# Attention with one shared score square per head, and the own triangles on GpSimd

## The chip, the cores and the metric

The kernel runs on one core of a Trainium2 chip. Its time is device microseconds of one launch. A core has TensorE (matmuls, PE in the profile), VectorE (DVE), ScalarE (ACT), GpSimd (POOL) and SyncE (SP, which issues the DMAs). Each engine works through its own instructions in order; between engines only semaphores order the work.

## The reference

Windowed attention with sinks, then two mixing blocks. Cut to what matters:

```
scores = q @ k.T / sqrt(64)                 # 2 batches, 8 heads, 768 positions
keep   = (key position < 4) | (0 <= query - key < 128)
a      = softmax(where(keep, scores, -1e9))
x      = a @ v                              # then heads side by side: 2 x 768 x 512
h      = relu(x @ w_in);  u, v = halves of h
out1   = (u * (w_spatial @ layernorm(v) + b_spatial)) @ w_out
y      = out1 + (relu(out1.T @ w_tok1) @ w_tok2).T
out    = y + relu(y @ w_ch1) @ w_ch2
```

## The kernel before

The attention works on tiles of 128 queries: NT = 6 per batch, TILES = 12, so 96 heads of work (a head is one tile and one of the 8 heads). The window is 128 long, so the queries of tile i see keys of tile i (the own tile, where the key is not later than the query: a lower triangle) and of tile i-1 (the previous or left-hand tile, where the key is less than 128 back: an upper triangle without its diagonal), and the sinks. `k_hi` and `k_lo` hold, per head, a band of 288 columns: 128 keys of one tile, 32 sink columns, 128 keys of the other. Even tiles have their own keys first, odd ones last. Each fp32 operand is split into a high and a low part.

The loops of all engines run over the same steps n = 0 to 119. In step n (n < 96) head n is scored, and older heads are moved on:

- TensorE: `score(n)` (lines 965 and 966, two matmuls into one of two banks), a share of the next stage (`first_quarters`, lines 950 to 952), `turn_pair(m)` in step 2m+3 (line 989: the transposes of the probabilities of heads 2m and 2m+1, in groups of four heads also `turn_sinks`, line 997), the rest of the share, `values(m)` in step 2m+5 (line 1023, and line 1031 for the sinks), and once per tile `turn_x` (line 1005). The order is written out by hand: TensorE does not go on past `values(m)` before the transposed probabilities are there.
- VectorE: `mask_scores(n)` (line 780: adds the mask and takes the smallest score), the copy of the odd pairs from PSUM (`pair_out`, line 788), `x_out`, `x_low`, `q_low`, and the moments and normalisation of the next stage.
- ScalarE: `exps(n)` (line 611), `sinks_gather` (line 619, steps with n % 4 == 0), the copy of the even pairs (line 627), `sinks_out`, `x_high`, `q_high` (line 586, n % 4 == 1), `weight_high` and `first_out`.
- GpSimd: `k_prepare` in steps with n % 4 == 0, for the group of four heads scored four steps later (line 515 makes `k_hi`, line 517 `k_lo`; only the first two groups' `k_hi` are made by ScalarE, line 579), `low_weight`, and for the next stage `root` and `split_vn` (lines 543, 548, 550), which fall in steps with n % 4 == 0 too, behind `k_prepare`: `split_vn` in 32, 40, 44, 52, 60, 68, 76, 84, 92, `root` in 28, 36, 40, 48, 56, 64, 72, 80, 88.
- SyncE loads q, k and v of coming groups, each when its buffer is free (`k_ready`, `q_ready`, `valued`).

A tile that is not the first of its batch has two 128x128 blocks per head, so a pair of heads takes four transposes and eight value matmuls. A masked entry gets 1e9 added to the negated score, and its exponential is 0.

Of the kernel before, what the change touches and what calls it, by code (L numbers as in the profile page):

```python
# [17 lines left out]
U32 = mybir.dt.uint32  # L19
# [110 lines left out]
MASK_FIRST, MASK_SECOND, MASK_EVEN, MASK_ODD = 0, P, P + BAND, P + 2 * BAND  # L130
MASK_COLS = P + 3 * BAND


def width(t):
    return P if t % NT == 0 else BAND


def mask_at(t):
    i = t % NT
    return MASK_FIRST if i == 0 else MASK_SECOND if i == 1 else MASK_ODD if i % 2 else MASK_EVEN  # L140


def blocks(t):

    i = t % NT
    own = (0 if i % 2 == 0 else P + SINKS, t % 3)
    return [own] if i == 0 else [(P + SINKS if i % 2 == 0 else 0, (t - 1) % 3), own]
# [29 lines left out]
assert all(at % P == 0 for at in (A_V, A_PROBS, A_PT, A_PTS, A_CAT, A_X, B_X, X_SLOT, B_WIN, C_VN, D_U, E_V, E_STAGE, E_ID))  # L177
# [20 lines left out]
def build(nc, qT, kT, kS, vL, vS_in, w_in, w_sp, b_sp, w_out, w_t1, w_t2, w_c1, w_c2, rel, key, params,  # L198
          gqT, gkT, gvL, outT):
    with ExitStack() as ctx:  # L200
# [11 lines left out]
        k_hi = at("k_hi", A_K_HI, [H, BAND], F32R)  # L212
        k_lo = at("k_lo", A_K_LO, [H, BAND], F32R)
# [6 lines left out]
        masked = at("masked", A_MASKED, [N_MASKED, BAND])  # L220
        probs = at("probs", A_PROBS, [N_PROB, BAND])
# [6 lines left out]
        rel_sb, key_sb, diag_keep, prev_keep, sink_keep, first_keep, second_keep = (scratch[:, i, :] for i in range(7))  # L228
# [69 lines left out]
        scored, masked_ready, exped = sem("scored"), sem("masked_ready"), sem("exped")  # L298
        gathered = sem("sink_columns_gathered")
        turned = sem("turned")  # L300
        pt_act, pt_dve, pt_sink = sem("pt_by_scalar"), sem("pt_by_vector"), sem("pt_sinks")
# [195 lines left out]
        def _(pool):  # L497
# [8 lines left out]
            def k_prepare(g):  # L506
# [46 lines left out]
            for n in range(N_STEP + 4):  # L553
# [6 lines left out]
                if n % 4 == 2 and n // 4 < EARLY:  # L560
                    low_weight(n // 4)
# [13 lines left out]
        def _(act):  # L575
# [46 lines left out]
            def pair_out(m):  # L622
                cols = 2 * P * len(blocks(m // 4))
# [640 lines left out]
```

## Time and profile before

| | |
|---|---|
| median of 3 runs | 509.32 us (509.27 to 510.44) |
| the profiled execution | 509.37 us, span 507.5 us |
| TensorE matmuls, busy | 492.1 us (97%) |
| VectorE, ScalarE, GpSimd, busy | 211.1, 163.5, 171.0 us |
| granted clock of TensorE | 1.0 of full speed |

The span is what the profiler saw; the 1.9 us beside it lie around it. Matmuls overlap in the profile, so how closely their starts follow each other says more than their busy time. In timelines the first number is the start in us from the start of the span, the second the duration.

### The profile page before, as it was taken

How to read it: one execution, taken by the hardware profiler on the slowest of the kernel's cores; microseconds unless marked ns; L12 is line 12 of the kernel's file. 1: busy time of each engine (PE TensorE's matmuls, PEld its weight loads, DVE VectorE, ACT ScalarE, POOL GpSimd, SP SyncE). 2: the span in 40 equal slices, each digit the busy share in tenths (PEclk: the TensorE clock that was granted, in tenths of full speed). 3: DMA queues.
4: the chain of work that ended last, by engine and by line, in shares of the span. 5: the costliest groups of instructions: out<-in, count | busy, mean ns of one | idle time of the engine just before them, and what ended most of it. 6: DMA issues, size and time to landing. Idle time of an engine off the chain costs nothing.

```text
span 507.5 us, 7154 instructions
## 1 busy us (share of the span) xinstructions
PE 492.1 (97%) x2664; PEld 436.1 (86%) x2664; DVE 211.1 (42%) x527; ACT 163.5 (32%) x343; POOL 171.0 (34%) x185
## 2 busy tenths in 40 slices
PE   3899999999999999999999999999999999999997
PEld 2788989999999899999888898888888888888885
DVE  5577777677676416754222232112131131211212
ACT  5577656565556242112342232010010010010010
POOL 3655653654451488701305057970000000000000
PEclk9999999999999999999999999999999999999999
DMA  7455322432311134300202013420020000100002
GB/s 238 150 166 170 112 77 86 137 118 91 106 43 33 61 96 134 89 0 1 77 1 65 19 45 102 136 72 0 1 83 1 0 1 0 70 14 0 1 0 83
DMA packets 19189, 34.03 MB, mean 67 GB/s; under 512 B 2256, under 2 KB 4560, under 8 KB 19152
## 3 DMA queue, kind: packets, MB, share of 16 engines
q1 hardware_dynamic: 19008, 33.55, 21.1%
q8 instruction: 22, 0.36, 0.3%
q14 instruction: 15, 0.12, 0.1%
q10 hardware_dynamic: 144, 0.00, 0.0%
HBM read 30.39 MB, written 3.15 MB: 66 GB/s over the span
## 4 chain that ended last, share of the span: by engine, by line
PE 89%; POOL 4%; DMA 2%; DVE 2%; issue 2%; ACT 1%; SPq 0%; ACTq 0%; POOLq 0%; DVEq 0%
PE bank L950 24%; PE bank L951 24%; PE bank L952 24%; PE bank L1023 6%; PE bank L989 3%; PE bank L965 2%; PE bank L966 2%; PE bank L1031 1%; PE bank L1182 1%; PE bank L1005 1%; POOL win_lo L539 1%; POOL k_lo L517 1%; DMA stage<-w_in 1%; DMA stage<-w_sp 1%; POOL wsp_lo L539 1%
## 5 line engine op out<-in xcount | busy, mean ns | idle before, releaser
L939 DVE SCALAR_TENSOR_TENSOR hch_lo<-bank,hch_hi 128x512 fp32r<-128x512 f32 x36 | 24.9, 692 | 153.8 <-ACT hch_hi L728 153.8
L728 ACT ACTIVATE hch_hi<-bank 128x512 fp32r<-128x512 f32 x36 | 21.5, 598 | 169.0 <-PE bank L952 169.0
L611 ACT ACTIVATE probs<-masked,small 128x288 f32<-128x288 f32 (+1 forms) x96 | 49.0, 512 | 49.5 <-DVE small L780 49.2
L780 DVE CUSTOM_DVE_ANT_0 masked<-bank,masks 128x288 f32<-128x288 f32 (+1 forms) x96 | 41.0, 428 | 38.9 <-PE bank L966 33.8
L952 PE MATMUL bank<-up_hi,wc_lo 128*128 128x512 f32 x144 | 56.0, 389 | 0.0
L951 PE MATMUL bank<-up_lo,wc_hi 128*128 128x512 f32 x144 | 56.0, 389 | 0.0
L950 PE MATMUL bank<-hch_hi,wc_hi 128*128 128x512 f32 x144 | 56.0, 389 | 0.0
L951 PE MATMUL bank<-hch_lo,wc_hi 128*128 128x512 f32 x144 | 56.0, 389 | 0.0
L950 PE MATMUL bank<-up_hi,wc_hi 128*128 128x512 f32 x144 | 56.0, 389 | 0.0
L952 PE MATMUL bank<-hch_hi,wc_lo 128*128 128x512 f32 x144 | 56.0, 389 | 0.0
L1023 PE MATMUL bank<-v_sl,p_t 128*128 128x66 f32 x352 | 46.8, 276 | 0.0
L1023 PEld LDWEIGHTS bank<-v_sl,p_t 128*128 128x128 f32 x352 | 45.8, 199 | 0.4
L965 PE MATMUL bank<-k_hi,q_st 128*128 128x288 f32 (+1 forms) x96 | 35.4, 371 | 10.1 <-DVE q_st L769 8.0
L517 POOL TENSOR_TENSOR k_lo<-k_raw,k_hi 128x512 fp32r<-128x512 f32 x24 | 34.0, 1415 | 5.8 <-ACT k_hi L579 4.0
L950 PE MATMUL bank<-wsp_hi,vn_hi 128*128 128x384 f32 x96 | 32.1, 335 | 0.9 <-POOL vn_lo L550 0.9
L951 PE MATMUL bank<-wsp_lo,vn_hi 128*128 128x384 f32 x96 | 32.1, 334 | 0.0
L952 PE MATMUL bank<-wsp_hi,vn_lo 128*128 128x384 f32 x96 | 32.1, 334 | 0.0
L952 PEld LDWEIGHTS bank<-up_hi,wc_lo 128*128 128x128 f32 x144 | 27.0, 188 | 5.7
L952 PEld LDWEIGHTS bank<-hch_hi,wc_lo 128*128 128x128 f32 x144 | 27.0, 188 | 5.7
L950 PEld LDWEIGHTS bank<-hch_hi,wc_hi 128*128 128x128 f32 x144 | 27.1, 188 | 5.6
L951 PEld LDWEIGHTS bank<-up_lo,wc_hi 128*128 128x128 f32 x144 | 27.0, 188 | 5.6
L951 PEld LDWEIGHTS bank<-hch_lo,wc_hi 128*128 128x128 f32 x144 | 27.0, 188 | 5.6
(121 smaller groups left out, 1022.7 us busy)
## 6 DMA issues: line engine op xcount, KB each, us to landing
k_raw<-kT SPq DMA_DIRECT2D x24, 256.0 KB, 3.1
q_raw<-qT SPq DMA_DIRECT2D x24, 256.0 KB, 2.9
stage<-w_c SPq DMA_DIRECT2D x24, 256.0 KB, 2.7
v_sl<-vL SPq DMA_DIRECT2D x12, 264.0 KB, 2.9
outT<-out_sb SPq DMA_DIRECT2D x12, 256.0 KB, 2.1
stage<-w_sp SPq DMA_DIRECT2D x12, 192.0 KB, 2.5
stage<-w_in SPq DMA_DIRECT2D x8, 256.0 KB, 3.6
stage<-w_out SPq DMA_DIRECT2D x4, 256.0 KB, 3.2
```

What stands on the lines that cost most here:

```text
L517: pool.tensor_tensor(k_lo[:, hs, c0:c0 + P], raw, k_hi[:, hs, c0:c0 + P], ALU.subtract).then_inc(k_ready, 1)
L539: pool.tensor_tensor(lo, staged(n), hi, ALU.subtract).then_inc(w_lo_ready, 1)
L611: act.activation(probs[:, n % N_PROB, 0:w], masked[:, n % N_MASKED, 0:w], ACT.Exp, bias=least[:, n % 8:n % 8 + 1], scale=-1.0).then_inc(ex ...
L728: act.activation(hch_hi[:, u[2] % N_HCH, :], bank[:, :], ACT.Relu).then_inc(hi_ready, 1)
L780: dve.tensor_tensor_reduce(masked[:, n % N_MASKED, 0:w], score_bank[n % 2][:, 0:w], masks[:, m:m + w], 1.0, 3e38, ALU.add, ALU.min, least[ ...
L939: dve.scalar_tensor_tensor(out=hch_lo[:, f % N_HCH, :], in0=bank[:, :], scalar=0.0, in1=hch_hi[:, f % N_HCH, :], op0=ALU.max, op1=ALU.subt ...
L950: pe.matmul(out, a_hi, b_hi, start=first, stop=False, skip_group_check=skip)
L951: pe.matmul(out, a_hi, b_lo, start=False, stop=False, skip_group_check=skip)
L952: return pe.matmul(out, a_lo, b_hi, start=False, stop=last, skip_group_check=skip)
L965: pe.matmul(score_bank[n % 2][:, 0:w], q, k_hi[:, h, 0:w], start=True, stop=False)
L989: ins = pe.transpose(tr_bank[n % 2][:, at_:at_ + P], probs[:, head % N_PROB, c:c + P], ident[:, :])
L1023: ins = pe.matmul(bank[:, DV * place:DV * place + DV], p_t[:, m % N_PT, at_:at_ + P], v_sl[:, slot, DV * h:DV * h + DV], start=m % 2 == 0 ...
```

## The change

For the merged tiles (`merged(t)`: i >= 2) the two triangles share one 128x128 square. TensorE scores the whole band as before. VectorE then copies, inside the PSUM bank, the own scores over the left-hand square where the key is not later than the query (`copy_predicated` with `tri_own`), and masks, as before in one instruction, only the square and the 32 sink columns beside it: 160 columns. ScalarE takes the exponential of those 160. TensorE transposes one square per head. ScalarE copies the two transposed squares of every pair into the first half of `p_t`; GpSimd multiplies them by the triangle `tri_turned` into the second half, which then holds the own part alone. With w for the whole square and o for its own part, the values are w times v of the previous tile plus o times (v own - v previous); GpSimd makes these differences (`value_difference`, two per tile, n % 4 == 1). The value matmuls stay eight per pair.

Tile 1 and tile 7 (i = 1) keep two squares per head, but are scored without the sink columns between them, 256 columns; their pairs are copied half by ScalarE and half by VectorE (`second_head`). All `k_hi` are now made by ScalarE (`k_high`, in steps with n % 4 == 0, behind the exponential, the gather and the copies of that step). The odd pairs' copies leave VectorE. One of the three sets of mask tables goes.

```diff
+def merged(t):
+    return t % NT >= 2
...
+def squares(t):
     i = t % NT
+    return [0] if i == 0 else [0, P] if i == 1 else [0] if i % 2 else [P]
...
+HALVED = [m for m in range(N_PAIR) if m // 4 % NT]
...
@@ GpSimd
-                if g >= 2:
-                    pool.wait_ge(s_k[g % 2], 16 * (g // 2 + 1))
-                    if g >= 4:
-                        pool.wait_ge(scored, 4 * (g - 1))
-                    pool.tensor_scalar(k_hi[:, hs, c0:c0 + P], raw, 1.0, 1.0, ALU.mult, ALU.mult).then_inc(k_high_done, 1)
                 pool.wait_ge(k_high_done, g + 1)
                 pool.tensor_tensor(k_lo[:, hs, c0:c0 + P], raw, k_hi[:, hs, c0:c0 + P], ALU.subtract).then_inc(k_ready, 1)
+            def value_difference(t, half):
+                cols = slice(GV * half, GV * half + GV)
+                pool.wait_ge(s_v[t % 3], 16 * (t // 3 + 1))
+                pool.wait_ge(s_v[(t - 1) % 3], 16 * ((t - 1) // 3 + 1))
+                pool.wait_ge(valued, 4 * (t - 1) + 2 * half + 2)
+                pool.tensor_tensor(v_diff[:, cols], v_sl[:, t % 3, cols], v_sl[:, (t - 1) % 3, cols], ALU.subtract)\
+                    .then_inc(diff_ready, 1)
+            def own_triangles(m):
+                whole, own = p_t[:, m % N_PT, 0:2 * P], p_t[:, m % N_PT, 2 * P:4 * P]
+                pool.wait_ge(pt_act, m + 1)
+                pool.tensor_tensor(own.rearrange("p (h c) -> p h c", c=P), whole.rearrange("p (h c) -> p h c", c=P),
+                                  tri_turned.unsqueeze(1).to_broadcast([P, 2, P]), ALU.mult).then_inc(pt_own, 1)
...
                     low_weight(n // 4)
+                for m in HALVED:
+                    if turn_step(m) == n and merged(m // 4):
+                        if m // 4 % NT == 2 and m % 4 == 0:
+                            pool.wait_ge(pt_own, halved_n[m] - 1)
+                        own_triangles(m)
+                if n % 4 == 1 and (n // 8, n % 8 // 4) in diff_n:
+                    value_difference(n // 8, n % 8 // 4)
@@ ScalarE
+                act.wait_ge(s_k[g % 2], 16 * (g // 2 + 1))
+                if g >= 4:
+                    act.wait_ge(scored, 4 * (g - 1))
+                act.activation(k_hi[:, 4 * half:4 * half + 4, c0:c0 + P], k_raw[:, g % 2, :].rearrange("p (h c) -> p h c", c=P),
                                ACT.Copy).then_inc(k_high_done, 1)
...
+                if m in halved_n and not merged(m // 4):
+                    act.wait_ge(pt_own, halved_n[m])
...
-                for m in range(0, N_PAIR, 2):
+                for m in range(N_PAIR):
                     if turn_step(m) == n:
                         pair_out(m)
...
+                if n % 4 == 0 and 2 <= n // 4 + 1 < N_GROUP:
+                    k_high(n // 4 + 1)
@@ VectorE
+                bank = score_bank[n % 2]
+                even, odd = bank[:, 0:P], bank[:, P + SINKS:BAND]
...
+                if merged(t):
+                    own, previous = (odd, even) if t % 2 else (even, odd)
+                    dve.copy_predicated(previous, tri_own.bitcast(U32), own).then_inc(own_placed, 1)
                 if n >= N_MASKED:
                     dve.wait_ge(exped, n - N_MASKED + 1)
+                if merged(t):
+                    dve.wait_ge(own_placed, placed_n[n])
+                dve.tensor_tensor_reduce(masked[:, n % N_MASKED, cols], bank[:, at_], masks[:, m:m + at_.stop - at_.start],
                                          1.0, 3e38, ALU.add, ALU.min, least[:, n % 8:n % 8 + 1]).then_inc(masked_ready, 1)
@@ TensorE
-                    for c, _ in blocks(m // 4):
+                    for c in squares(m // 4):
                         ins = pe.transpose(tr_bank[n % 2][:, at_:at_ + P], probs[:, head % N_PROB, c:c + P], ident[:, :])
...
+                pe.wait_ge(pt_act, m + 1)
+                if m in halved_n:
+                    pe.wait_ge(pt_own, halved_n[m])
+                if (t, g % 2) in diff_n and m % 2 == 0:
+                    pe.wait_ge(diff_ready, diff_n[t, g % 2])
...
+                    else:
+                        parts = [(P * n, v_sl[:, (t - 1) % 3, :]), (2 * P + P * n, v_diff)]
```

## Rows read from the trace of the kernel before

**Rows 1.** The page, part 1: busy us (share of the span) xinstructions of each engine.

```profile
PE 492.1 (97%) x2664; PEld 436.1 (86%) x2664; DVE 211.1 (42%) x527; ACT 163.5 (32%) x343; POOL 171.0 (34%) x185
```

**Rows 2.** Two stretches: length, busy us (instructions) of PE, PEld, DVE, ACT, POOL.

```profile
41.50:54.00 12.50, 12.26 (x88) 10.98 (x87) 9.36 (x31) 8.89 (x21) 6.79 (x8) 1.00 0.34 108
137.00:151.00 14.00, 14.00 (x100) 13.18 (x100) 9.75 (x30) 8.08 (x19) 6.63 (x7) 1.00 0.23 66
```

**Rows 3.** Waits, 0 to 190 us: who waited for whom, us in total, times, longest.

```profile
ACT probs L611 <- DVE small L780: 49.2, 69, 3.1
...
PE bank L965 <- DVE q_st L769: 8.0, 3, 7.1
```

**Rows 4.** Groups by line and shape, 0 to 190 us: busy us, mean ns, idle before.

```profile
L611 ACT ACTIVATE probs<-masked,small 128x288 f32<-128x288 f32 x80 | 42.7, 534 | 41.9 <-DVE small L780 41.7
L780 DVE CUSTOM_DVE_ANT_0 masked<-bank,masks 128x288 f32<-128x288 f32 x80 | 36.4, 455 | 32.2 <-PE bank L966 27.3 <-issue 4.3
L517 POOL TENSOR_TENSOR k_lo<-k_raw,k_hi 128x512 fp32r<-128x512 f32 x24 | 34.0, 1415 | 5.8 <-ACT k_hi L579 4.0
...
L989 PE MATMUL bank<-ident,probs 128*128 128x128 f32 x176 | 29.2, 286 | 0.0
...
L515 POOL TENSOR_SCALAR k_hi<-k_raw 128x512 fp32r<-128x512 f32 x22 | 14.1, 639 | 36.1 <-PE bank L966 36.1
L788 DVE COPY p_t<-bank 128x512 f32<-128x512 f32 x20 | 13.8, 690 | 4.6 <-PE bank L989 4.5
...
L627 ACT ACTIVATE p_t<-bank 128x512 f32<-128x512 f32 x20 | 11.6, 579 | 0.0
...
L611 ACT ACTIVATE probs<-masked,small 128x128 f32<-128x128 f32 x16 | 6.3, 398 | 7.5 <-DVE small L780 7.5
...
L780 DVE CUSTOM_DVE_ANT_0 masked<-bank,masks 128x128 f32<-128x128 f32 x16 | 4.6, 290 | 6.7 <-PE bank L966 6.4
...
L627 ACT ACTIVATE p_t<-bank 128x256 f32<-128x256 f32 x4 | 1.5, 369 | 0.0
L525 POOL TENSOR_TENSOR k_lo<-ks_raw,k_hi 128x256 fp32r<-128x256 f32 x2 | 1.5, 736 | 0.2
...
L751 DVE SCALAR_TENSOR_TENSOR mask_scratch<-mask_scratch,small 128x128 f32<-128x128 f32 x1 | 0.3, 339 | 0.0
```

**Rows 5.** Order in time, 142 to 152 us (steps 83 to 88): start us, us, engine.

```profile
142.29 1.47 POOL L517 TENSOR_TENSOR k_lo<-k_raw,k_hi 128x512 fp32r<-128x512 f32 x1
...
143.73 0.62 POOL L548 TENSOR_SCALAR vn_hi<-v_sb 128x512 fp32r<-128x512 f32 x1
...
144.44 1.29 POOL L550 TENSOR_TENSOR vn_lo<-v_sb,vn_hi 128x512 fp32r<-128x512 f32 x1
144.52 0.29 PE L965 MATMUL bank<-k_hi,q_st 128*128 128x288 f32 x1
...
144.65 0.30 PE L966 MATMUL bank<-k_lo,q_st 128*128 128x288 f32 x1
...
144.70 0.54 ACT L611 ACTIVATE probs<-masked,small 128x288 f32<-128x288 f32 x1 [0.98 <-DVE small L780]
...
145.14 0.29 ACT L619 ACTIVATE p_cat<-probs 128x128 f32<-128x128 f32 x1
145.31 0.60 PE L989 MATMUL bank<-ident,probs 128*128 128x128 f32 x4
...
145.74 0.27 PE L997 MATMUL bank<-ident,p_cat 128*128 128x128 f32 x1
...
147.88 0.62 ACT L586 ACTIVATE q_st<-q_raw 128x512 fp32r<-128x512 f32 x1
...
149.21 1.00 PE L1023 MATMUL bank<-v_sl,p_t 128*128 128x66 f32 x8
```

**Rows 6.** Order in time, 69.5 to 75 us: exponential of step 40, values of step 43.

```profile
69.85 0.54 ACT L611 ACTIVATE probs<-masked,small 128x288 f32<-128x288 f32 x1 [0.96 <-DVE small L780]
...
74.19 1.00 PE L1023 MATMUL bank<-v_sl,p_t 128*128 128x66 f32 x8
```

More of the change, by code:

```diff
@@ L175 @@
 COLS = E_ID + P
-assert all(at % P == 0 for at in (A_V, A_PROBS, A_PT, A_PTS, A_CAT, A_X, B_X, X_SLOT, B_WIN, C_VN, D_U, E_V, E_STAGE, E_ID))
+assert H * DV <= 5 * P
+assert all(at % P == 0 for at in (A_V, A_DIFF, A_PROBS, A_PT, A_PTS, A_CAT, A_X, B_X, X_SLOT, B_WIN, C_VN, D_U, E_V, E_STAGE, E_ID))
 A_WSP = 0
@@ L210, in build @@
         banks = [ctx.enter_context(nc.psum_tensor(f"bank{i}", [P, 512], F32)) for i in range(8)]
-        k_hi = at("k_hi", A_K_HI, [H, BAND], F32R)
-        k_lo = at("k_lo", A_K_LO, [H, BAND], F32R)
+        k_hi_flat = at("k_hi", A_K_HI, [H * BAND + SINKS], F32R)
+        k_lo_flat = at("k_lo", A_K_LO, [H * BAND + SINKS], F32R)
+        k_hi, k_lo = (flat[:, 0:H * BAND].rearrange("p (h c) -> p h c", h=H) for flat in (k_hi_flat, k_lo_flat))
         q_st = at("q_st", A_Q, [2, 512], F32R)
@@ L227, in build @@
         scratch = at("mask_scratch", B_X + X_SLOT, [8, P])
[L228 removed]
+        rel_sb, key_sb, diag_keep, prev_keep, sink_keep, first_keep, second_keep, square_keep = (scratch[:, i, :] for i in range(8))
+        tri_own, tri_turned = masks[:, TRI_OWN:TRI_OWN + P], masks[:, TRI_TURNED:TRI_TURNED + P]
         x_hi = [at(f"x_hi{i}", B_X + X_SLOT * i, [KT, HALF], F32R) for i in range(2)]
@@ L870, in _ @@
                     mask_scores(n)
-                for m in range(1, N_PAIR, 2):
-                    if turn_step(m) == n:
-                        pair_out(m)
+                for m in HALVED:
+                    if turn_step(m) == n and not merged(m // 4):
+                        second_head(m)
                 for g in range(N_GROUP):
@@ L959, in score @@
                     pe.wait_ge(k_ready, g + 1)
-                if h == 0 and t % NT == 1:
+                if h == 0 and t % NT == 2:
                     pe.wait_ge(ks_ready, t // NT + 1)
@@ L964, in score @@
                 q = q_st[:, g % 2, P * (n % 4):P * (n % 4) + P]
-                pe.matmul(score_bank[n % 2][:, 0:w], q, k_hi[:, h, 0:w], start=True, stop=False)
-                pe.matmul(score_bank[n % 2][:, 0:w], q, k_lo[:, h, 0:w], start=False, stop=True).then_inc(scored, 1)
+                high, low, out = k_hi[:, h, :], k_lo[:, h, :], score_bank[n % 2][:, 0:BAND]
+                if t % NT == 0:
+                    high, low, out = k_hi[:, h, 0:P], k_lo[:, h, 0:P], score_bank[n % 2][:, 0:P]
+                if t % NT == 1:
+                    high, low = beside_sinks(k_hi_flat, h), beside_sinks(k_lo_flat, h)
+                    out = score_bank[n % 2][:, 0:2 * P].rearrange("p (b c) -> p b c", b=2)
+                pe.matmul(out, q, high, start=True, stop=False)
+                pe.matmul(out, q, low, start=False, stop=True).then_inc(scored, 1)
             def wait_turn_bank(n):
@@ L972, in wait_turn_bank @@
                 kind, m = TURNS[n - 2]
-                if kind == "pair" and m % 2 == 0:
-                    pe.wait_ge(pt_act, m // 2 + 1)
-                if kind == "pair" and m % 2 == 1:
-                    pe.wait_ge(pt_dve, m // 2 + 1)
+                if kind == "pair":
+                    pe.wait_ge(pt_act, m + 1)
                 if kind == "sink":
```

108 lines of the change are left out of this document (59 added, 49 removed).

## The prediction

> **What bounds the kernel now.** Start with the page's busy shares: TensorE's matmuls are busy 97% of the span, VectorE 42%, ScalarE 32%, GpSimd 34% [rows 1]. The change touches only the attention stage, the first 165 us or so, so I read that stage. In two stretches of it TensorE is busy 98 and 100% of the time and GpSimd about half [rows 2]. The waits say the same from the other side: ScalarE's exponentials wait 49.2 us in 69 waits for the masked scores, which follow TensorE's matmuls, and TensorE itself waits for the queries 8.0 us, in three waits, the longest 7.1 us at the very start [rows 3]. From about 30 us on the matmuls follow each other without a gap. So any TensorE work taken out is worth its issue time, as long as nothing that TensorE waits for arrives later than it does now. The third thing to read is therefore the order in time inside one group of four heads, with the distance between a result and TensorE's need of it [rows 5]. That distance decides this case.
>
> **TensorE's saving.** In 8 of the 12 query tiles (i = 2 to 5 of each batch) the turn of a head needs one 128x128 transpose instead of two: 64 of the 176 [rows 4] go. Four of them take from 145.31 to 145.74 us, where the next matmul starts [rows 5], so 0.108 us each: 64 x 0.108 = 6.9 us. The score matmuls of tile 7 are 256 columns wide, not 288: by the 0.13 us from 144.52 to 144.65 for 288 columns [rows 5], 0.014 us x 16 = 0.2 us (those of tile 1 lie in the start, which TensorE does not bound). The value matmuls stay at 352. Saving: 7.1 us. Each pair of heads is 0.22 us shorter.
>
> **VectorE.** Per merged head it gains a copy_predicated of 128x128 from a PSUM bank to itself, which the trace does not show. Bounds: 0.29 us (a 128-column masking) below and 0.69 us (a 128x512 copy) above; I take 0.34, the three-operand 128x128 row [rows 4]. Then a wait on its own semaphore, 0.03. The masking that follows is 160 columns, not 288: from 0.455 and 0.290 for 288 and 128 columns [rows 4], 0.13 less. Per head +0.24 us; against that the copies of odd pairs go (0.69 each, two per tile). Per tile 8 x 0.24 - 2 x 0.69 = +0.5 us on 9.36 us busy in 12.5 [rows 2]: with the shorter tile (12.5 - 0.9) 85%. It is not the bound, but every score reaches ScalarE 0.22 us later. The Trainium skill, "VectorE: DVE Perf Modes", section on the TRN2 errata, gives 120 cycles plus one per element at 0.96 GHz for a PSUM source; an estimate from that page is 0.26 us for 128 columns. No row here shows this operation. By that figure the copy would be 0.08 us cheaper than what I take and the forecast about 0.7 us lower.
>
> **ScalarE.** The exponentials fall by about 0.11 us (0.534 and 0.398 us at 288 and 128 columns [rows 4]). It evicts all 48 pairs at 256 columns (0.369) where it had 20 at 0.579 and 4 at 0.369: +4.6 us over the stage. It takes the 22 high parts of k from GpSimd, 0.63 us each (as L586, 0.62 at 147.88 [rows 5]): +13.9. In the 137 to 151 stretch it was busy 8.08 of 14 us [rows 2], so the load fits. What matters is where k_high stands: behind exps(n), the gather and any copies in step n with n % 4 == 0. Now GpSimd makes k_hi itself as soon as the previous head is scored, and the k_lo that belongs to step 84 starts at 142.29, 2.4 us ahead of exps(84) at 144.70 [rows 5].
>
> **GpSimd.** It loses 14.1 us of k_hi [rows 4], gains 32 products of 128x256 with two SBUF inputs and 16 value differences of 128x264. The nearest row is L525, a 128x256 two-input operation, 0.736 us [rows 4]; below it lies half of an undisturbed 512-column one (1.29 at 144.44 [rows 5], so 0.64), above it half of the longest k_lo (1.59, so 0.80). At 0.74 and 0.75: 23.7 + 12.0 us. Net +21.6 us over some 100 us in which it was half idle. Throughput fits, latency does not. The differences stand behind the products and are due four steps later, after the next k_lo has run, so I cost them at nothing; without that cover each is 0.75 us.
>
> **The chain that TensorE will wait for.** In order on GpSimd, step n (n % 4 == 0): k_lo, which now waits for ScalarE's k_high of the same step; root, if due; split_vn, if due (one tile of eight steps each); then in step n+1 own_triangles of the odd pair. TensorE's value matmuls of that pair stand in step n+3 and block all that follows. For n = 84, from the present start of exps(84) at 144.70 [rows 5]: copy and wait +0.22; exponential 0.33 (0.44 from 144.70 to the gather at 145.14, less 0.11); gather 0.25; k_high 0.63; k_lo 1.35 (from 1.27 when nothing runs beside it to 1.59; 1.42 is the mean [rows 4]); vn_hi and vn_lo 2.0 (143.73 to 144.44 + 1.29); product 0.74. Sum 5.52: it ends at 150.2. TensorE gets to these matmuls now at 149.21, after the change 0.44 us earlier (two turns lie between): 148.77. It is 1.4 us late. Before the change the same vn_hi, vn_lo ran from 143.73, under nobody's wait.
> The same sum for the other groups. What counts is the distance from exponential to value matmuls less the two turns, 149.21 - 0.44 - 144.70 = 4.07 us here. There are 15 such groups (20 to 48 and 68 to 92). Steps 44, 68 and 92 have 4.06 or 4.07: 1.4 each. Step 32 has 3.96: 1.5. Step 40 also has root in it (0.55): 69.85 + 6.05 against 74.19 - 0.44 [rows 6]: 2.2. Step 76 has more of the next stage's matmuls in it, distance 5.08: 0.4. Groups without split_vn need 3.5 us (with root 4.05): step 24 (distance 3.22) 0.3, step 28 (3.57, with root) 0.5, the others are between 0 and 1.1 us early. Together 4 x 1.4 + 1.5 + 2.2 + 0.4 + 0.8 = 10.5 us.
> Smaller ones: TensorE's sink transposes wait for the gather, and where they now follow with 0.2 us to spare (gather's end 145.43, transpose 145.74 [rows 5]) they are some 0.2 us late, or 0.37 at step 20; that counts only in groups not late anyway: 1.0. Even pairs in tiles 2 and 3, where VectorE is nearly full: 0.25 x 2 = 0.5. The first 29 us are a chain through ScalarE and VectorE around the queries; k_high and a pair's copy enter it: 0.4.
> Loss: 10.5 + 1.0 + 0.5 + 0.4 = 12.4 us.
>
> **What is hidden.** k_lo ends 3.7 us later than now (147.5 for 143.7), but its own scores, those of step 88, come only behind the value matmuls at 149.21 [rows 5]. SyncE's next load of k waits for k_lo; behind it stand a load of q and one of v; they are due eight steps on, some 14 us, and land in 3.1. The tables lose one set in step 17. After step 96 the order is as before, so what the attention stage gains or loses reaches the end unchanged.
>
> **Sum.** 509.37 (the profiled execution; the median of the three shown is 509.32) - 7.1 + 12.4 = 514.7 us.
>
> **Rivals.**
> A, cover holds: the GpSimd products arrive in time and only the saving and the start count: 509.4 - 7.1 + 0.4 + 0.5 = 503.2. For it: GpSimd is idle half the time, ScalarE 40%. The Trainium skill's "Perfetto Trace Analysis", section Identifying Performance Opportunities, says that gains come from relieving the most-contended engine, which here is TensorE; by that rule alone the change gains. Against it: k_lo can't start before exps(n), and the sum above needs only in-order queues. It would need 1.4 us less in a chain of 5.5.
> B, partly covered: each group 0.5 us less late than reckoned, because operations overlap more or my copy is too dear. The list becomes 4 x 0.9 + 1.0 + 1.7 = 6.3, with 0.9 for the rest: 509.4 - 7.1 + 7.2 = 509.5, 507 to 511.
> C, VectorE becomes the bound: at 0.69 us a copy_predicated adds 8 x 0.35 = 2.8 us per tile, 9.9 + 2.8 = 12.7 us in a tile of 11.6: tiles 2 and 3 lose about 1 us each, and each of some 12 late groups 0.35: 514.7 + 2 + 4.2 = 521. It decides from a copy of about 0.55 us up (9.9 + 8 x 0.21 = 11.6). For it: the operation isn't in the trace, and reads and writes PSUM. Against it: every 128-column row is under 0.35.
> That the matmuls aren't saved can't be: the transposes are left out of the program.
>
> **How the numbers follow.** Forecast 514.7 (own range 511 to 519) 0.62; A 0.17; B 0.11; C 0.10. Within 0.3%, 507.8 to 510.8 us, is about what can't be told from no change. Faster: A and a quarter of B, 0.20. Same: half of B, 0.06. Slower: the forecast, C and the rest of B, 0.74. The range runs from 504 to 520.5: k_lo at 1.27 or 1.59, the copy at 0.29 or 0.5 and the product 0.1 us either way move some 8 to 12 late groups by up to 0.5 us each, which is 4 to 5 us around the forecast; toward A it is opened until about 0.2 is outside.
>
> **What would show it.** Right: k_lo (L517's successor) starts after the exponential of its own step, about 1.4 us after it; own_triangles in steps 33, 41, 45, 69, 85, 93 starts behind vn_lo; TensorE's value matmuls show idle time ahead of them released by GpSimd, in sum about 10 us, each long one 1.3 to 2.3 us; the transposes number 112. Wrong: less than 4 us of such waits, or waits ahead of the scores for VectorE in their place, or a copy_predicated above 0.5 us.

## The result and the profile after

The changed kernel takes 521.27 us (median of 4 runs, 520.67 to 521.47) against 509.88 us (509.27 to 510.88): ratio 1.022, 95% interval 1.0198 to 1.0241. It is slower by 11.4 us; the forecast was 5.3 us slower, and 521.27 lies just above the top of the range. The profiled execution took 520.67 us, span 518.9 us.

The page of the changed kernel, part 1, beside [rows 1]:

```profile
PE 493.5 (95%) x2600; PEld 431.4 (83%) x2600; DVE 213.5 (41%) x576; ACT 169.3 (33%) x386; POOL 192.0 (37%) x211
```

TensorE has 64 instructions fewer but a busy time 1.4 us longer. The ends of matmuls are modelled, so this row can't show the saving; the starts can (below). The span grew by 11.4 us while GpSimd rose to only 37%. The busy time by group (columns as in [rows 4]) has the terms of the sum:

```profile
L553 POOL TENSOR_TENSOR k_lo<-k_raw,k_hi 128x512 fp32r<-128x512 f32 x24 | 30.6, 1276 | 42.4 <-ACT k_hi L640 38.3 <-PE bank L1110 4.1
L671 ACT ACTIVATE probs<-masked,small 128x160 f32<-128x160 f32 x64 | 27.4, 429 | 45.1 <-DVE small L851 44.8
...
L567 POOL TENSOR_TENSOR p_t<-p_t,masks 128x256 f32<-128x256 f32 x32 | 24.0, 749 | 17.1 <-ACT p_t L689 17.0
...
L1069 PE MATMUL bank<-ident,probs 128*128 128x128 f32 x112 | 22.4, 298 | 0.0
...
L851 DVE CUSTOM_DVE_ANT_0 masked<-bank,masks 128x160 f32<-128x160 f32 x64 | 20.8, 325 | 9.9 <-DVE bank L846 1.0
...
L846 DVE COPY_PREDICATED bank<-masks,bank 128x128 f32<-128x128 uint32 x64 | 18.7, 291 | 26.1 <-PE bank L1048 25.6
L689 ACT ACTIVATE p_t<-bank 128x256 f32<-128x256 f32 x48 | 17.5, 366 | 0.8 <-PE bank L1069 0.8
...
L560 POOL TENSOR_TENSOR v_diff<-v_sl 128x264 f32<-128x264 f32 x16 | 15.4, 965 | 0.0
```

Read it against the prediction: 112 transposes; the copy_predicated 0.291 us (forecast 0.34); the masking of 160 columns 0.325; the exponential 0.429; the product 0.749 (forecast 0.74); the copies of pairs 0.366; k_lo 1.276 (forecast 1.35). Only the differences of the values, 0.965 for 0.75, cost more. No duration explains 6 us more than forecast. The waits, columns as in [rows 3]:

```profile
POOL k_lo L553 <- ACT k_hi L640: 38.3, 22, 4.4
...
PEld bank L1110 <- issue: 7.1, 8, 2.1
...
PEld bank L1077 <- issue: 6.7, 14, 1.2
PE bank L1110 <- POOL p_t L567: 5.4, 5, 1.9
...
PE bank L1077 <- ACT p_cat L679: 3.3, 6, 1.0
...
PEld bank L1085 <- ACT p_t L689: 1.5, 7, 0.2
```

GpSimd now waits 38.3 us for ScalarE's `k_hi`, and its k_lo starts 1.2 us after the exponential of its own step, as forecast (1.4). TensorE waits for GpSimd's products (L1110, 5.4 us, five waits) as forecast, but "issue" ahead of the same weight loads (7.1 us, 8) names the same stalls or parts of them, so these rows must not be added. And there are two waits of similar weight that the forecast had small or not at all: the sink turns for the gather (L1077, 6.7 and 3.3), and the turns of x for ScalarE's copy of the odd pair (L1085).

The order in time that answers to [rows 5], steps 84 to 87 of the changed kernel:

```profile
153.44 0.30 DVE L846 COPY_PREDICATED bank<-masks,bank 128x128 f32<-128x128 uint32 x1 [0.37 <-PE bank L1048]
...
153.88 0.33 DVE L851 CUSTOM_DVE_ANT_0 masked<-bank,masks 128x160 f32<-128x160 f32 x1
...
154.25 0.43 ACT L671 ACTIVATE probs<-masked,small 128x160 f32<-128x160 f32 x1 [0.42 <-DVE small L851]
...
154.59 0.29 ACT L679 ACTIVATE p_cat<-probs 128x128 f32<-128x128 f32 x1
154.79 0.61 ACT L640 ACTIVATE k_hi<-k_raw 128x512 fp32r<-128x512 f32 x1
...
155.00 0.14 PEld L1077 LDWEIGHTS bank<-ident,p_cat 128*128 128x128 f32 x1 [0.30 <-issue]
...
155.48 1.27 POOL L553 TENSOR_TENSOR k_lo<-k_raw,k_hi 128x512 fp32r<-128x512 f32 x1 [1.32 <-ACT k_hi L640]
...
156.01 0.36 ACT L689 ACTIVATE p_t<-bank 128x256 f32<-128x256 f32 x1
...
156.43 0.42 PEld L1085 LDWEIGHTS bank<-ident,x_nat 128*128 128x128 f32 x4 [0.19 <-ACT p_t L689]
...
156.71 0.62 POOL L599 TENSOR_SCALAR vn_hi<-v_sb 128x512 fp32r<-128x512 f32 x1
...
157.41 1.30 POOL L601 TENSOR_TENSOR vn_lo<-v_sb,vn_hi 128x512 fp32r<-128x512 f32 x1
...
158.50 0.38 PE L1069 MATMUL bank<-ident,probs 128*128 128x128 f32 x2
158.68 0.72 POOL L567 TENSOR_TENSOR p_t<-p_t,masks 128x256 f32<-128x256 f32 x1
...
159.54 0.41 PE L1110 MATMUL bank<-v_sl,p_t 128*128 128x66 f32 x2 [0.66 <-POOL p_t L567]
```

Follow the chain. VectorE takes up the score of step 84 at 153.44 with the copy, starts the masking 0.44 us later, and the exponential starts at 154.25. Gather 154.59, `k_hi` 154.79, k_lo 155.48, vn_hi 156.71, vn_lo 157.41, product 158.68, end 159.40: 5.15 us after the start of the exponential, where the prediction had 5.30 without the copy's 0.22. TensorE had turned the next pair at 158.50 and got to the values at 159.54, idle for 0.66 us until the product. But look at what happened before: at 155.00 the sink turn's weight load had waited 0.30 us behind the gather, and at 156.43 the turn of x had waited 0.19 us for the copy of 156.01. In [rows 5] the sink turn follows the turns without a gap.

The longest such group is that of step 32, where the product itself is slow too:

```profile
61.38 1.28 POOL L601 TENSOR_TENSOR vn_lo<-v_sb,vn_hi 128x512 fp32r<-128x512 f32 x1
...
61.45 1.76 DVE L833 SCALAR_TENSOR_TENSOR q_st<-q_raw,q_st 64x512 fp32r<-64x512 f32 x1
...
62.62 1.18 POOL L567 TENSOR_TENSOR p_t<-p_t,masks 128x256 f32<-128x256 f32 x1
...
63.94 0.41 PE L1110 MATMUL bank<-v_sl,p_t 128*128 128x66 f32 x2 [1.47 <-POOL p_t L567]
```

TensorE loses 1.47 us here. VectorE's low part of q (L833) takes 1.76 us instead of the 0.69 it takes alone, and the product beside it 1.18 instead of 0.73.

### The profile page after: what moved, and what is told of

Read it like the earlier page. It is cut to its first block, busy times and chain, and to the rows that moved or that the text cites. A ratio compares the mean times of both kernels' runs of the same rounds, so it can differ in the third digit from the quotient of the medians.

```text
span 518.9 us, 7209 instructions
## 1 busy us (share of the span) xinstructions
PE 493.5 (95%) x2600; PEld 431.4 (83%) x2600; DVE 213.5 (41%) x576; ACT 169.3 (33%) x386; POOL 192.0 (37%) x211
## 4 chain that ended last, share of the span: by engine, by line
PE 80%; DVE 9%; POOL 3%; issue 3%; ACT 2%; DMA 1%; DVEq 0%; ACTq 0%; SPq 0%; POOLq 0%
PE bank L1022 23%; PE bank L1024 22%; PE bank L1023 22%; PE bank L1110 5%; DVE masked L851 2%; DVE q_st L833 2%; PE bank L1047 2%; DVE bank L846 1%; PE bank L1048 1%; PE bank L1085 1%; PE bank L1069 1%; PE bank L1117 1%; PE bank L1268 1%; POOL vn_lo L601 1%; POOL k_lo L553 1%
## 5 line engine op out<-in xcount | busy, mean ns | idle before, releaser
L671 ACT ACTIVATE probs<-masked,small 128x160 f32<-128x160 f32 (+2 forms) x96 | 41.9, 437 | 58.6 <-DVE small L851 57.6
L553 POOL TENSOR_TENSOR k_lo<-k_raw,k_hi 128x512 fp32r<-128x512 f32 x24 | 30.6, 1276 | 42.4 <-ACT k_hi L640 38.3
L1047 PE MATMUL bank<-k_hi,q_st 128*128 128x288 f32 (+2 forms) x96 | 35.7, 373 | 10.5 <-DVE q_st L833 8.2
L1110 PE MATMUL bank<-v_sl,p_t 128*128 128x66 f32 x224 | 39.6, 286 | 5.5 <-POOL p_t L567 5.4
L851 DVE CUSTOM_DVE_ANT_0 masked<-bank,masks 128x160 f32<-128x160 f32 (+2 forms) x96 | 32.0, 335 | 25.1 <-PE bank L1048 12.1
L1110 PEld LDWEIGHTS bank<-v_sl,p_t 128*128 128x128 f32 x224 | 34.9, 208 | 8.4 <-issue 7.1
L583 POOL TENSOR_SCALAR wc_hi<-stage 128x512 fp32r<-128x512 f32 x24 | 14.8, 618 | 48.0 <-PE bank L1024 47.7
L1047 PEld LDWEIGHTS bank<-k_hi,q_st 128*128 128x128 f32 x96 | 20.0, 208 | 14.2 <-issue 7.1
L1022 PEld LDWEIGHTS bank<-up_hi,wc_hi 128*128 128x128 f32 x144 | 27.1, 188 | 5.6
```

The source lines that it names most:

```text
L583: pool.tensor_scalar(hi, staged(n), 1.0, 1.0, ALU.mult, ALU.mult).then_inc(w_hi_ready, 1)
L671: act.activation(probs[:, n % N_PROB, cols], masked[:, n % N_MASKED, cols], ACT.Exp, bias=least[:, n % 8:n % 8 + 1], scale=-1.0).then_inc( ...
L851: dve.tensor_tensor_reduce(masked[:, n % N_MASKED, cols], bank[:, at_], masks[:, m:m + at_.stop - at_.start], 1.0, 3e38, ALU.add, ALU.min, ...
L1022: pe.matmul(out, a_hi, b_hi, start=first, stop=False, skip_group_check=skip)
L1047: pe.matmul(out, q, high, start=True, stop=False)
L1110: ins = pe.matmul(bank[:, DV * place:DV * place + DV], p_t[:, m % N_PT, at_:at_ + P], v[:, DV * h:DV * h + DV], start=first, stop=False, s ...
```

## The experiments

For each: edit, expectation on record, median of its runs and ratio to the kernel before on the same chip with its 95% interval. "Against the changed kernel" is the difference of the ratios (the changed one's is 1.0220) times 509.5 us; it is uncertain by 1.4 to 1.9 us, as the intervals of both ratios enter it. Below, a "late" figure comes from the traces: the starts of scores, turns and values lined up pair by pair with the kernel before; that is one execution of each version.

**1. k_hi back on GpSimd, ahead of k_lo.**

```diff
 # GpSimd, k_prepare
+if g >= 2:
+    pool.wait_ge(s_k[g % 2], 16 * (g // 2 + 1))
+    if g >= 4: pool.wait_ge(scored, 4 * (g - 1))
+    pool.tensor_scalar(k_hi[:, hs, c0:c0 + P], raw, 1.0, 1.0, ALU.mult, ALU.mult)
 # ScalarE, step n
-if n % 4 == 0 and 2 <= n // 4 + 1 < N_GROUP: k_high(n // 4 + 1)
```

> The changed kernel, with the k_hi of groups 2 to 23 made by GpSimd again, just ahead of k_lo, as before the change. Order theory (k_lo can't start before ScalarE has done the exponential of its own step, so vn_hi, vn_lo and the product of the odd pair come late, and TensorE's value matmuls wait): k_lo starts ahead of its step's exponential again, the seven groups with split_vn lose their wait (8 us in the changed kernel's trace, counted against the 0.22 us that each such pair should have saved), and the time falls from 521.3 to 513, although GpSimd gets 14 us of work back. Rival, load theory (VectorE and ScalarE are too full or slowed, whatever GpSimd's order): ScalarE is 14 us lighter, but the waits ahead of the sink and x turns stay, so the time falls by no more than 2 us, to 519 or above.

Measured: 517.09 us, 1.0157 (1.0131 to 1.0184): 3.2 us less than the changed kernel, where the order theory had 8. Of the late products (6.5 us in the changed kernel) about 4 go; the sink turns stay as late as they were, 7.1 us for 6.4.

**2. split_vn one step later, behind the product.**

```diff
-if NORMAL_AT[t] == n - 1: split_vn(t)
+if NORMAL_AT[t] == n - 2: split_vn(t)
```

> The changed kernel, with split_vn on GpSimd one step later, behind own_triangles of the odd pair; k_high stays on ScalarE. Order theory: the product comes 2.0 us earlier in seven groups, which leaves no wait in them but perhaps 0.5 us in step 40: the time falls by 6 us, to 515. Load theory: 521, within 1 us. If only k_lo's own lateness mattered and not split_vn: 520.

Measured: 516.56 us, 1.0142 (1.0118 to 1.0166), 4.0 us less of the 6 expected. Its waits:

```profile
PEld bank L1077 <- issue: 9.9, 15, 1.2
...
PE bank L1077 <- ACT p_cat L679: 6.5, 11, 1.0
```

Of the values' waits for the products one of 0.2 us is left. But the waits of the sink turns rose (9.9 and 6.5 us for 6.7 and 3.3): what the product no longer held up, the gather now does. The two hide each other.

**3. Odd pairs' copies back on VectorE** (merged tiles).

```diff
-# ScalarE: pair_out(m) for every m
+# ScalarE: even m only; VectorE: tensor_copy of 256 columns for odd m
```

> The changed kernel, with the copies of the odd pairs of merged tiles (256 columns) back on VectorE; GpSimd's product waits for them there. In the changed trace the x turn starts 0.3 us behind the end of the value matmuls in seven tiles, since the bank it writes is freed by ScalarE's copy of the odd pair. Bank theory: that goes, 7 x 0.32 = 2.2 us, and ScalarE is 6 us lighter: 518.5. The waits for products stay, as k_lo sets them. Rival, VectorE is the fuller engine: 16 copies of 0.42 us delay the masking of the next head and with it the gather; the time stays at 521 or rises to 523.

Measured: 521.85 us, 1.0255 (1.0234 to 1.0276), 1.8 us more, where the bank theory had 2.8 less. The turns of x no longer wait (1.9 us gained), the sink turns gain 1.0, and the late products cost 1.1 us more. Then something happens that is not the order of the engines:

```profile
80.50 0.41 PE L1127 MATMUL bank<-v_sl,p_t 128*128 128x66 f32 x2 [1.99 <-POOL p_t L576]
...
83.60 0.44 PE L1064 MATMUL bank<-k_hi,q_st 128*128 128x288 f32 x1
83.84 0.44 PE L1065 MATMUL bank<-k_lo,q_st 128*128 128x288 f32 x1
```

After TensorE's wait of 1.99 us its granted clock is 0.50 from 81.64 to 85.06 us, the 1.2 GHz level: a score matmul of 288 columns takes 0.24 us (83.60 to 83.84), in the changed kernel 0.14 at the same place (83.29 to 83.43). From the values of step 43 to the turn of step 45 this trace loses 1.6 us, the changed kernel's 0.1. The changed kernel's trace waits 1.91 us at 81.09, and its clock stays at 1.00. The mean granted clock was 0.996 or 0.997 in all four runs of this experiment, and 0.999, 1.0, 0.999 and 0.996 in those of the changed kernel. So about 1.6 of the 1.8 us are the clock's, which fell in this version and mostly not in the other; what remains is too small to call, and whether the edit brought the fall about is not shown. Whether VectorE or ScalarE is the better place for these copies is not shown. Only the score of step 29, in tile 3, shows VectorE short of room: it is 0.4 us later than in the changed kernel.

**4. The product cut to one column.** It leaves out the own part of the transposed probabilities, all but one column.

```diff
-pool.tensor_tensor(own, whole, tri_turned.unsqueeze(1).to_broadcast([P, 2, P]), ALU.mult)
+pool.tensor_tensor(own[:, 0:1], whole[:, 0:1], tri_turned[:, 0:1], ALU.mult)
```

> The changed kernel, with the product of own_triangles cut to one column of 128x1 where it was 128x256: the own part of p_t is left out of the computation, the waits stay as they are. Order theory: the product is the last 0.75 us of the chain; it falls to about 0.3 us at most, so each of eight late groups is 0.5 to 0.65 us less late: 521.3 - 4.5 = 517. Load theory: GpSimd's product costs nothing on the path, 521.

Measured: 517.03 us, 1.015 (1.0123 to 1.0178), 3.6 us less. The product takes 0.205 us in it for 0.749, and each of the five long waits is 0.5 us shorter. Even so the kernel stays 7.6 us above the kernel before: the size of the product is the smaller part of the problem.

**5. The kernel before, with every k_hi on ScalarE.**

```diff
-# GpSimd: k_hi for g >= 2
+# ScalarE, step n % 4 == 0, behind exps, gather and copies: k_high(n // 4 + 1)
```

> The kernel before the change, with one part of the change alone: all k_hi made by ScalarE, in steps with n % 4 == 0 behind exps(n), the gather and the copies. Order theory: k_lo and split_vn come as late as in the changed kernel, but here no product for TensorE stands behind them, so it costs little: 509.3 to 510.8, for 14 us more on ScalarE. If ScalarE's load itself were the price (load theory): 513 or more.

Measured: 508.86 us, 0.9983 (0.9973 to 0.9993). The same move that costs 3.2 us in the changed kernel costs nothing here (it gains 0.9 us): no product stands behind k_lo.

**6. No copy_predicated.** It leaves out the own scores; everything else, the product too, is done.

```diff
-dve.copy_predicated(previous, tri_own.bitcast(U32), own).then_inc(own_placed, 1)
-if merged(t): dve.wait_ge(own_placed, placed_n[n])
```

> The changed kernel without copy_predicated and its wait: the own scores are left out of the square. VectorE is 64 x 0.34 us lighter and each masking 0.40 us earlier. Order theory with GpSimd alone: 0.4 us less in each of eight late groups, 3 us: 518. With the gather counted too (TensorE's sink transposes wait for it in 14 groups, and everything before it moves by 0.4): 6 us, 515. If VectorE bounds the stage: 512 or less.

Measured: 513.61 us, 1.0081 (1.005 to 1.0112), 7.1 us less. The sink turns and the turns of x are on time (their pairs are shorter by the whole 0.22 us each); the late products stay, 7 us. Pair by pair, the sink turns gain 6.2 us against the changed kernel, the turns of x 2.3 and the scores of tiles 2 and 3 about 1. Against that this trace, too, has a stretch at half the clock, after a wait of 1.82 us: 0.50 from 76.99 to 80.40 us, 1.6 us lost; the mean granted clock was 0.995 to 0.997 in its four runs. So the 0.3 to 0.44 us that the copy puts ahead of each exponential are worth the 7 us measured, and by an estimate from these rows some 8 to 9 at an even clock, most of it through the results that ScalarE makes behind the exponential.

**7. Split behind the product and the gather ahead of the exponential of its step.**

```diff
+if n % 4 == 0 and n // 4 - 1 in sink_n: sinks_gather(n // 4 - 1)
 if n < N_HEAD: exps(n)
-if n % 4 == 0 and n // 4 - 1 in sink_n: sinks_gather(n // 4 - 1)
```

> As a2_split_behind, and ScalarE gathers the sink columns ahead of exps(n), which they don't need, not behind it. In a2_split_behind's trace the plain pairs have their whole saving (3.3 us over 15), but the 15 pairs with a sink turn are 6.2 us longer than before between turn and values, where they should be 3.3 shorter. Gather theory: the sink transpose stands behind a gather that waits for an exponential it doesn't need; with 0.43 us less it is in time in most groups: 516.6 - 8 = 508.5. Rival: something else holds these pairs, ScalarE's turn through k_high and the copies or GpSimd: 515 or above.

Measured: 513.89 us, 1.0083 (1.0066 to 1.0099), 7.0 us less; a miss, 5 us above what was expected. The sink turns and the products still lose 2.1 us each, the turns of x lose 4.0 for 2.1, and the start is 1.6 us late at step 16.

**8. The same with k_hi on GpSimd.** Edits 1, 2 and 7 together.

> As c2_split_gather, and k_hi back on GpSimd as in a1_khi_gpsimd. Theory: the start loses its 1.3 us (lag at step 16 is -0.2 us in a1 against 1.1), products are in time everywhere, only the x turns wait (2.2 us) and VectorE in tiles 2 and 3 (1): 509.3 - 7.1 + 3.2 = 505.5 to 506.5. Rival: GpSimd, with 14 us of k_hi again and 36 us of new work, is now full in the tiles where it also splits weights, and the time is no better than c2's.

Measured: 512.39 us, 1.0055 (1.0038 to 1.0072), 8.4 us less; a miss again. The trace shows what was left. ScalarE in it, in the step after a gather:

```profile
142.08 0.43 ACT L676 ACTIVATE probs<-masked,small 128x160 f32<-128x160 f32 x1 [1.00 <-DVE small L854]
...
142.42 0.36 ACT L694 ACTIVATE p_t<-bank 128x256 f32<-128x256 f32 x1
```

ScalarE stands idle for 1.00 us in front of an exponential and only then copies the pair, whose turn TensorE had long finished. With most waits for gather and products gone, the turns of x wait longer for this copy, up to 1.0 us each; between values and next score the sink groups lose 3.9 us, 2.4 in the changed kernel.

**9. All four: as 8, and ScalarE's copies ahead of the exponential too.**

```diff
+for m in range(N_PAIR):
+    if turn_step(m) == n and merged(m // 4): pair_out(m)
 if n < N_HEAD: exps(n)
```

> The changed kernel with all three reorderings and a fourth: k_high(g >= 2) on GpSimd ahead of k_lo, the split of v_norm behind the products of its step, the gather of the sinks ahead of exps(n), and, new, ScalarE's copies of the turned pairs of merged tiles ahead of exps(n) too. Theory (what is left of the loss in the version without this fourth step, 512.4 us, is ScalarE's order: exps(n) waits for the masking, which waits for the placing, and the copies stand behind it): the x turns no longer wait (2 to 3 us) and the odd products start some 0.4 us sooner (plain and sink steps, 2 to 3 us), so 506 to 508 us, below the kernel before (509.5). Rival (the placing's delay of the exponentials itself is what costs): the exponentials now also stand behind a copy whose turn may end late, so the time stays at 512 us or rises to 514.

Measured: 505.76 us (504.77 to 506.2), 0.9926 (0.9909 to 0.9942) with 509.74 beside it: 15.0 us less than the changed kernel, and 3.8 us (0.7%) less than the kernel before. This is the fastest version. Its order in time, the same group as above:

```profile
142.14 0.27 PE L1083 MATMUL bank<-ident,p_cat 128*128 128x128 f32 x1
...
142.34 0.38 ACT L694 ACTIVATE p_t<-bank 128x256 f32<-128x256 f32 x1 [0.30 <-PE bank L1075]
...
142.80 0.73 POOL L572 TENSOR_TENSOR p_t<-p_t,masks 128x256 f32<-128x256 f32 x1 [0.16 <-ACT p_t L694]
...
143.09 0.61 PE L1091 MATMUL bank<-ident,x_nat 128*128 128x128 f32 x4
...
144.21 0.63 POOL L604 TENSOR_SCALAR vn_hi<-v_sb 128x512 fp32r<-128x512 f32 x1
...
145.33 0.34 PE L1116 MATMUL bank<-v_sl,p_t 128*128 128x66 f32 x2
```

The gather's turn (142.14) follows the transposes without a gap; the pair's copy starts at 142.34 with ScalarE waiting for TensorE, not the other way round; the turn of x at 143.09 and the values at 145.33 start with no idle time ahead of them, and vn_hi (144.21) stands behind the product (142.80). TensorE's waits for gathers, products and pairs' copies are 0.2 to 0.4 us each kind, over the whole stage. Between the traces of 8 and 9 lie 7.9 us: the turns of x account for 3.7, the pairs with a sink turn for 2.4, and 1.0 is a wait behind the attention stage (see below). What 9 still loses shows at the score of step 72, where TensorE's weight load waits 0.56 us for VectorE's low part of q: that one takes 1.52 us there, beside vn_lo and a product.

**10. Only the copies ahead of the exponential.** Otherwise the changed kernel.

> The changed kernel with only ScalarE's copies of the turned pairs of merged tiles moved ahead of exps(n). Theory (ScalarE's order): the x turns' wait of 0.32 us in seven steps goes (2.2 us), and the late products get their input up to 0.4 us sooner in the four or five odd pairs whose product isn't held by vn_lo: 521.3 - 2.2 - 1 to 2 = 517 to 518 us. Rival (the delay of the exponentials by the placing is the cost in itself): 521 us or above, as the exponentials move back further by the copy's 0.34 us.

Measured: 522.09 us, 1.0247 (1.0225 to 1.0269), 1.4 us more, which is within the uncertainty. The time is the rival's number, its mechanism is not to be seen: from the second score matmul of step 84 to its exponential it takes 1.14 us here (153.96 to 155.10), as in the changed kernel. No copy of a pair stands in a step with n % 4 == 0, where `k_hi` is made. At step 97 this trace is 0.9 us behind that of the changed kernel, and the terms are these: the turns of x gain 2.1 us and the sink turns 1.0; the products of groups 68 and 84 cost 1.5 more; the start, ahead of the first edited instruction, is 0.9 later; and the granted clock is 0.50 from 81.79 to 85.20 us, after a wait of 1.91 us, which costs 1.6. The three other runs have a mean granted clock of 0.993 for this one's 0.996. So the edit by itself gained in the attention stage, about 1.6 us by these rows (an estimate), and the clock and the start took it away. Why the product of group 84 is later:

```profile
159.32 0.78 DVE L836 SCALAR_TENSOR_TENSOR q_st<-q_raw,q_st 64x512 fp32r<-64x512 f32 x1
...
159.51 1.18 POOL L567 TENSOR_TENSOR p_t<-p_t,masks 128x256 f32<-128x256 f32 x1
...
160.84 0.41 PE L1113 MATMUL bank<-v_sl,p_t 128*128 128x66 f32 x2 [1.41 <-POOL p_t L567]
```

The values wait 1.41 us here, 0.66 in the changed kernel. The product starts 4.41 us after the exponential, 4.43 in the changed kernel, but it takes 1.18 us for 0.72: here VectorE's low part of q is already running, there it started 0.11 us behind the product. The rest is that nothing earlier in the group held TensorE up. The trace of experiment 6 shows the same in this group (1.19 us, a wait of 1.32) with every exponential sooner. The same edit measured −5.5 us (7 to 11), −6.6 (8 to 9) or +1.4 (here): its worth depends on which wait is left behind it, and a single difference of 1 to 2 us can be the clock's.

**11. As 9, with k_hi on ScalarE.**

> As the version with four reorderings, but k_hi stays on ScalarE as in the change. Theory: k_hi on ScalarE made no difference to the kernel before (508.9 against 509.8) and cost 1.5 us in the changed one, through k_lo's and with it the products' later start; with the copies ahead of the exponentials ScalarE reaches k_hi 0.3 us later still: 1.5 to 2.5 us above the version with four reorderings, 508 to 510 us. Rival (k_hi's place is harmless once the products stand ahead of the split): within 0.5 us of the version with four.

Measured: 508.66 us (10 runs), 0.9974 (0.9958 to 0.999), 2.9 us above 9 on the same chip by the medians, 2.4 by the ratios. The values wait for the products of three groups, 2.3 us, which the trace of 9 doesn't have. The profiled execution also has 1.0 us of the wait behind the stage that 9's lacks, so not all of the difference is the place of k_hi.

**12. The kernel before with the gather ahead of the exponential.**

> The kernel before with its gather of the sinks ahead of exps(n). There the gather is ready in time for the sink turns, whose waits are seen only in single tenths of a us. Theory (the gather's place matters only since the placing delays the exponentials): within 0.5 us of the kernel before, 509 to 510. Rival (the gather was late before as well, and the gain of some 2.7 us in the changed kernel is a gain of the order alone): 507 us.

Measured: 508.48 us, 0.9976 (0.9964 to 0.9987): 1.2 us faster; a little more than expected, and far from the rival's 2.5. The gather's place was nearly harmless before; part of 9's gain over the kernel before may be had without the change. How much more of its 3.8 us the other reorderings would give the kernel before was not tried.

## Why the prediction was wrong in size

The direction was right, and so was the mechanism in the main; the loss was 18.4 us where 12.4 were forecast. The next stage starts at 198.32 us instead of 186.96, 11.36 later; the starts lined up pair by pair give the terms:

| term | forecast | found |
| --- | --- | --- |
| TensorE's saving | 7.1 | 32 pairs, 0.22 each: 7.0 |
| values wait for the product | 10.5 | 6.5 |
| sink turns wait for the gather | 1.0 | 6.4 |
| turns of x wait for the odd pair's copy | none | 2.2 |
| scores late in tiles 2 and 3 | 0.5 | 1.1 |
| until step 16 | 0.4 | 1.1 |
| wait behind step 97 | none | 1.0 |
| rest, up to 11.36 | none | 0.1 |

**The saving** stood: [rows 5] gave 0.22 us a pair, and the pairs without a wait are shorter by 0.21 to 0.23.

**Products and gathers** have to be read together, 12.9 us for 11.5. By group the forecast of late products was 32: 1.5, 40: 2.2, 44, 68, 84 and 92: 1.4 each, 76: 0.4, 24 and 28: 0.8. Found: 1.6, 2.1, 0.85, 0.8, 0.8, 0, 0.3, 0. The chain itself was right (5.15 us behind the exponential for 5.30). But TensorE had been held up by the sink turn earlier in the same group, so the product was late by that much less: in the seven groups from 32 to 92 that were called late, product and gather sum to 9.8 us for 9.7. "Counts only in groups not late anyway" thus held for the sum, and experiment 2 shows the same from the other end: without late products the sink turns wait half as much again. In that sum a real error is hidden: step 92 has no further group of keys, so no k_lo in its chain, and its 1.4 us never came. In the other eight groups 3.1 us were lost for 1.8; the longest there is the sink turn of step 29 with 1.1.

**The delay of each exponential**, "every score reaches ScalarE 0.22 us later", was mis-sized (its own terms, 0.34 + 0.03 − 0.13, give 0.24). From the second score matmul to the exponential it took 0.84 us before (143.86 to 144.70) and 1.14 us after (153.11 to 154.25): 0.30. Not the copy (0.291 for 0.34) but the wait on VectorE's own semaphore was too small: 0.43 to 0.44 us lie between the two starts, some 0.14 for the wait, and 0.03 was taken, from no row. Experiment 6 shows what the whole delay is worth: 7.1 us or more.

**The step that failed** is ScalarE's: "the load fits. What matters is where k_high stands". The copies of the odd pairs were entered as load, and the order was examined for k_high alone. Such a copy now stands behind an exponential that waits for VectorE, and it frees the bank that `turn_x` writes; VectorE made it before. Seven turns of x are 0.26 to 0.34 us late, 2.2 us that no term had, the largest part of the 6 us missed. Experiments 3, 6 and 10 take this wait away in three ways, each time 1.9 to 2.3 us; and it grows as the other waits go: in experiments 7 and 8 it is 4.0 and 3.7 us. That is a part of why these two missed by 5 to 6 us; the rest is the start, some sink turns, and the wait behind step 97.

**"What the attention stage gains or loses reaches the end unchanged"** failed by 1.0 us. At step 97 the changed kernel is 10.34 us behind, at the next stage 11.36. The difference is one wait:

```profile
189.83 0.53 ACT L655 ACTIVATE wsp_hi<-stage 128x384 fp32r<-128x384 f32 x1 [3.77 <-DMA stage<-w_sp]
...
190.89 0.45 PE L1022 MATMUL bank<-x_hi,win_hi 128*128 128x384 f32 x1 [0.74 <-ACT v_sb L715]
```

ScalarE waits 3.77 us for a load of w_sp, 2.44 in the kernel before, and the copy that frees TensorE's bank stands behind it, in order. The traces of experiments 1, 2, 3, 6, 7, 8, 10 and 11 have this wait of TensorE (0.5 to 0.97 us); those of the kernel before and of 4, 5, 9 and 12 have 0.2 us of it or none. It follows neither the edits nor the order in the attention stage in any way that these runs show, and why the load comes later stays open.

**The cheap end.** The copy_predicated at 0.291 us lies at the lower bound of the range given. The Trainium skill, "VectorE: DVE Perf Modes", section on the TRN2 errata, gave an estimate of 0.26 us for it, from its column for PSUM to SBUF, while this copy goes from PSUM to PSUM; the trace has 0.291, between that and the 0.34 taken. The estimate would have moved the forecast away from the result. The rule of the Trainium skill's "Perfetto Trace Analysis", section Identifying Performance Opportunities, that relieving the most-contended engine is what generally gains, failed as applied to the whole change (rival A: 7.0 us less work for TensorE, 11.4 us more time), and agrees with experiment 9, which is 3.8 us below the kernel before once little arrives late.

**Rival C** reached 521, the time that was measured, by a mechanism that isn't there: the copy is 0.29 us, not 0.69, and the scores of tiles 2 and 3 are only 1.1 us late in all. VectorE's delay does matter, but through ScalarE's queue and not as a load. **Rival A** would have needed the waits gone; experiment 9 removes nearly all of them and lands at 505.8, near its 503.2. It is 1.5 us late at step 16 where 0.4 was taken, 1.1 of the missing 2.6 us.

**The start stays open.** In both kernels TensorE's matmuls run at half rate at first. The trace's record of the granted clock begins with the rise to 1.00, at 25.64 us in the kernel before and at 29.61 in the changed one; ahead of it there is no entry, and the views print 1.00 for want of one. So the pace of the matmuls has to be read. First the kernel before, then the changed one:

```profile
23.85 0.46 PE L965 MATMUL bank<-k_hi,q_st 128*128 128x288 f32 x1
24.11 0.44 PE L966 MATMUL bank<-k_lo,q_st 128*128 128x288 f32 x1
...
26.83 0.29 PE L966 MATMUL bank<-k_lo,q_st 128*128 128x288 f32 x1
26.95 0.29 PE L965 MATMUL bank<-k_hi,q_st 128*128 128x288 f32 x1
```

```profile
27.74 0.41 PE L1047 MATMUL bank<-k_hi,q_st 128*128 128x256 f32 x1
27.95 0.41 PE L1048 MATMUL bank<-k_lo,q_st 128*128 128x256 f32 x1
...
30.33 0.29 PE L1048 MATMUL bank<-k_lo,q_st 128*128 128x288 f32 x1
30.46 0.29 PE L1047 MATMUL bank<-k_hi,q_st 128*128 128x288 f32 x1
```

Before, 288 columns take 0.26 us (23.85 to 24.11), the pace of 1.2 GHz, and 0.12 us, that of 2.4 GHz, from 26.83 on. In the changed kernel 256 columns still take 0.21 us at 27.74 (1.2 GHz), and full pace is seen from 30.33 on. The rise comes at 29.85 us in the trace of experiment 9, and at 26.13, 25.18 and 25.71 in those of 1, 5 and 12. By and large, the later it comes, the later TensorE is at step 16: 0.4 us ahead of the kernel before with the rise at 25.18, 0.2 ahead at 26.13, 1.1 behind at 29.61 and 2.0 behind at 30.59. (Experiment 8 stands apart, with the rise at 27.53 and 1.2 behind; it is 1.0 us late at its very first score.) From 24 us on TensorE runs without a gap until the rise in all of them. In the changed kernel it goes from 1.0 us ahead at step 8 to 1.1 behind at step 16. Four more microseconds at half the clock are 2 us of full pace, an estimate from the two times of the rise, so the clock accounts for the size of this loss. Why it rises later in one execution than in another no experiment isolates.

## What to carry to other kernels

Where a queue is in order, a new short step is priced by everything that stands behind it until the next engine's need, and each consumer on that chain is checked in turn: here the exponential released a gather, a copy, a split and a product, and TensorE waited for the gather, the copy and the product in turn. Waits on one chain cover each other, so undoing them singly gave little (3.2, 4.0, and for the copies nothing clear of the noise) and all together 15.0; a test that removes the common cause (experiment 6) sizes it first. On the waiting engine, put what can already run (a copy, a gather of finished heads) ahead of what must wait. And before a difference of 1 to 2 us is put down to an edit, look at the granted clock of the stretch in both traces, and at where the lag between the two builds up.

## What the runs showed of the hardware

- GpSimd's and VectorE's operations with two SBUF inputs slow each other: VectorE's low part of q has a median of 0.69 us before and 1.03 after, up to 1.76 (61.45 above) beside vn_lo and a product; GpSimd's product is 1.18 beside it (62.62), 0.72 alone; the value difference 1.2 or 0.76. On GpSimd's side it was the operation that started while VectorE's ran that was slowed: the product of 158.68, started 0.11 us ahead of VectorE's, took 0.72. The Trainium skill, "GPSIMD Engine Reference", section Specifications, says that the SBUF interfaces are shared with VectorE, with contention with its instructions that have two SBUF inputs; these rows agree, with these sizes.
- A copy_predicated of 128 fp32 columns within a PSUM bank takes 0.28 to 0.30 us, as much as the 128-column masking [rows 4]; a dependent instruction on the same engine started 0.43 to 0.44 us after it did (153.44 and 153.88).
- After a wait TensorE's next matmul started about 0.14 us behind the end of what it waited for (product's end 159.40, values at 159.54).
- TensorE's granted clock fell to 0.50 for 3.41 us in experiments 3, 6 and 10, each time after waits of TensorE, the last of 1.8 to 2.0 us, and cost 1.6 us each time. In the changed kernel's trace a wait of 1.91 us had no such fall.
